# Attention and two expert layers on one core: output copies at the front of the half, two copies moved to ScalarE, values loaded ahead of stores

### Which function is being tuned?

```
scores = (1 / sqrt(64)) * q @ k.T
scores = where(block(i) >= block(j), scores, -1e9)        # blocks of 64 positions
attn   = exp(scores - max(scores))
attn   = attn / (sum(attn) + 1e-9)
x      = attn @ v                                          # (2304, 512) once the heads are joined

h = x @ w_in;  x = (h * tanh(softplus(h))) @ w_out                         # 512 -> 2048 -> 512
xn = x / sqrt(mean(x * x) + 1e-6) * rms_g
out = (silu(xn @ w_gate) * (xn @ w_val)) @ w_out2                          # 512 -> 1536 -> 512
```

### What does the change do?

Six things are changed in the attention loop. The copy of the value products out of bank 7 (`x_out`) now stands ahead of the transposes' copies on VectorE. The first half of tile 3 is transposed into bank 7, once that copy has ended, and no longer into the ring; it no longer waits for `pt24_out`, for which the second half now waits, while the wait for `pt4_out` is gone. ScalarE and no longer VectorE copies that first half out. ScalarE also copies tile 4's outputs (`x_last_out`). With nine uses left, each has a fixed bank of 4, 5 and 6. The sync engine issues the loads of the next values ahead of the stores of the finished pair.

```diff
-        (PV4, QUERIES, PT1, PT0_TAILS, KEYS, PT2A_4B, PT4A, PT2B, PT3A, PT3B), USES = range(10), 10
-        def ring(g, use):
-            return 4 + (USES * g + use) % 3
+        PV4, QUERIES, PT1, PT0_TAILS, KEYS, PT2A_4B, PT4A, PT2B, PT3B = (4 + i % 3 for i in range(9))
...
# sync engine
                 if g >= 2:
-                    store_pair(g - 2)
                     if g < PAIRS:
                         load_v(g)
+                    store_pair(g - 2)
...
# ScalarE
+            def x_last_out(g):
+                act.wait_ge(pv_end, g + 1)
+                need(act, x_end_stored[g % 2], 16 * (g // 2))
+                act.activation(x_end[g % 2][:], ps[:, PV4, 0:64], ACT.Copy).then_inc(x_last, 1)
...
                 exp_item(g, 0)
+                if g >= 2:
+                    x_last_out(g - 2)
                 if g + 1 < PAIRS:
                     queries_out(g + 1)
...
                 exp_item(g, 3)
+                act.wait_ge(pt3a_ps, g + 1)
+                act.activation(pT32[:, 0, :, 1], blocks(PVB, 4), ACT.Copy).then_inc(pt3a_out, 1)
                 act.wait_ge(pt3b_ps, g + 1)
-                act.activation(pT32[:, 1, :, 1], blocks(ring(g, PT3B), 4), ACT.Copy).then_inc(pt3b_out, 1)
+                act.activation(pT32[:, 1, :, 1], blocks(PT3B, 4), ACT.Copy).then_inc(pt3b_out, 1)
...
# VectorE
-            def probT3_out(g):
-                dve.wait_ge(pt3a_ps, g + 1)
-                dve.tensor_copy(pT32[:, 0, :, 1], blocks(ring(g, PT3A), 4)).then_inc(pt3a_out, 1)
...
                     normalise_last(g - 1)
-                if g >= 2:
-                    x_last_out(g - 2)
                 if last:
                     probT1_out(g - 1)
...
                     row_max(g, 3)
+                if last:
+                    x_out(g - 1)
                 probT24_out(g)
                 if cur:
                     if last:
                         probT4_out(g - 1)
                     probT2_out(g)
-                    probT3_out(g)
-                if last:
-                    x_out(g - 1)
...
# TensorE
                 if last:
                     pe.wait_ge(v_in[(g - 1) % 2], 48 * ((g - 1) // 2 + 1))
-                    need(pe, x_summed, g - 1)
                     pe.wait_ge(pt24_out, g)
...
+                    need(pe, x_summed, g)
+                    probT(g, 3, 0, PVB, 0).then_inc(pt3a_ps, 1)
                     pe.wait_ge(pt24_out, g + 1)
-                    probT(g, 3, 0, ring(g, PT3A), 0).then_inc(pt3a_ps, 1)
-                    need(pe, pt4_out, g)
-                    probT(g, 3, 1, ring(g, PT3B), 0).then_inc(pt3b_ps, 1)
+                    probT(g, 3, 1, PT3B, 0).then_inc(pt3b_ps, 1)
```

More of the change, by code:

```diff
@@ L201, in build @@
         PVB = 7
-        (PV4, QUERIES, PT1, PT0_TAILS, KEYS, PT2A_4B, PT4A, PT2B, PT3A, PT3B), USES = range(10), 10
-        def ring(g, use):
-            return 4 + (USES * g + use) % 3
+        PV4, QUERIES, PT1, PT0_TAILS, KEYS, PT2A_4B, PT4A, PT2B, PT3B = (4 + i % 3 for i in range(9))
         def key_bank(g):
-            return ring(g - 1, KEYS) if g else ring(-1, PT1)
+            return KEYS if g else PT1
         inverses = prob4[:, S:S + 8]
@@ L587, in queries_out @@
                 act.wait_ge(q_ps, g + 1)
-                act.activation(qT[g % 2][:, 0:512], ps[:, ring(g - 1, QUERIES)], ACT.Copy, scale=0.125)\
+                act.activation(qT[g % 2][:, 0:512], ps[:, QUERIES], ACT.Copy, scale=0.125)\
                     .then_inc(q_out, 1)
@@ L608, in _ @@
                 exp_item(g, 3)
+                act.wait_ge(pt3a_ps, g + 1)
+                act.activation(pT32[:, 0, :, 1], blocks(PVB, 4), ACT.Copy).then_inc(pt3a_out, 1)
                 act.wait_ge(pt3b_ps, g + 1)
-                act.activation(pT32[:, 1, :, 1], blocks(ring(g, PT3B), 4), ACT.Copy).then_inc(pt3b_out, 1)
+                act.activation(pT32[:, 1, :, 1], blocks(PT3B, 4), ACT.Copy).then_inc(pt3b_out, 1)
+            x_last_out(PAIRS - 2)
             act.wait_ge(pt4_ps, PAIRS)
-            act.activation(pT4[:], blocks(ring(PAIRS, KEYS), 4), ACT.Copy).then_inc(pt4_out, 1)
+            act.activation(pT4[:], blocks(KEYS, 4), ACT.Copy).then_inc(pt4_out, 1)
+            x_last_out(PAIRS - 1)
             def guess_both(q):
@@ L869, in probT1_out @@
                 dve.wait_ge(pt1_ps, g + 1)
-                src = ps[:, ring(g + 1, PT1)].rearrange("p (h a b) -> p h a b", h=2, b=P)
+                src = ps[:, PT1].rearrange("p (h a b) -> p h a b", h=2, b=P)
                 dve.tensor_copy(pT10[:, :, :, 1], src).then_inc(pt1_out, 1)
@@ L879, in probT0_out @@
                     dve.wait_ge(pt24_ps, PAIRS + 1)
-                dve.tensor_copy(pT10[:, :, 0, 0], blocks(ring(g + 1, PT0_TAILS), 2)).then_inc(pt0_out, 1)
+                dve.tensor_copy(pT10[:, :, 0, 0], blocks(PT0_TAILS, 2)).then_inc(pt0_out, 1)
             def probT24_out(g):
@@ L886, in probT24_out @@
                 if g == PAIRS:
-                    dve.tensor_copy(pT4_last, ps[:, ring(g, PT0_TAILS), 2 * P:3 * P]).then_inc(pt24_out, 1)
+                    dve.tensor_copy(pT4_last, ps[:, PT0_TAILS, 2 * P:3 * P]).then_inc(pt24_out, 1)
                     return
                 n = 4 if g else 3
-                dve.tensor_copy(pT32[:, 0, 0:n, 0], blocks(ring(g, PT2A_4B), n)).then_inc(pt24_out, 1)
+                dve.tensor_copy(pT32[:, 0, 0:n, 0], blocks(PT2A_4B, n)).then_inc(pt24_out, 1)
             def probT4_out(g):
                 dve.wait_ge(pt4_ps, g + 1)
-                dve.tensor_copy(pT4[:], blocks(ring(g + 1, PT4A), 4)).then_inc(pt4_out, 1)
+                dve.tensor_copy(pT4[:], blocks(PT4A, 4)).then_inc(pt4_out, 1)
             def probT2_out(g):
                 dve.wait_ge(pt2_ps, g + 1)
-                dve.tensor_copy(pT32[:, 1, 0:3, 0], blocks(ring(g, PT2B), 3)).then_inc(pt2_out, 1)
-            def probT3_out(g):
-                dve.wait_ge(pt3a_ps, g + 1)
-                dve.tensor_copy(pT32[:, 0, :, 1], blocks(ring(g, PT3A), 4)).then_inc(pt3a_out, 1)
+                dve.tensor_copy(pT32[:, 1, 0:3, 0], blocks(PT2B, 3)).then_inc(pt2_out, 1)
             def tails_out(g):
                 dve.wait_ge(tail_ps, g + 1)
-                bank = ring(g - 1, PT0_TAILS)
+                bank = PT0_TAILS
                 dve.tensor_scalar(qT[g % 2][:, 512:S], ps[:, bank, 256:320], 0.125, None, ALU.mult)
@@ L914, in x_out @@
                 dve.tensor_copy(x_sum[g % 2][:], ps[:, PVB]).then_inc(x_summed, 1)
[L916 to L920, removed]
             tails_out(0)
@@ L946, in _ @@
                     probT2_out(g)
-                    probT3_out(g)
-                if last:
-                    x_out(g - 1)
-            x_last_out(PAIRS - 1)
             def block_low(s, i):
@@ L1168, in queries @@
                 for t in range(4):
-                    tr = pe.transpose(ps[:, ring(g - 1, QUERIES), P * t:P * t + P], raw_q[g % 2][:, t], ident[:])
+                    tr = pe.transpose(ps[:, QUERIES, P * t:P * t + P], raw_q[g % 2][:, t], ident[:])
                 tr.then_inc(q_ps, 1)
             def tails(g):
-                bank = ring(g - 1, PT0_TAILS)
+                bank = PT0_TAILS
+                need(pe, tail_out, g)
                 pe.transpose(ps[:, bank, 256:384], raw_q[g % 2][:, 4], ident[:])
@@ L1231, in pv_last @@
                         rhs = pT4[:, j] if j < 4 else pT4_last
-                        mm = pe.matmul(ps[64 * p:64 * p + 64, ring(g + 2, PV4), 0:64], raw_v[g % 2][:, j, p, :],
+                        mm = pe.matmul(ps[64 * p:64 * p + 64, PV4, 0:64], raw_v[g % 2][:, j, p, :],
                                        rhs[:, 64 * p:64 * p + 64], start=j == 0, stop=j == 4, skip_group_check=True)
@@ L1419, in _ @@
                     pe.wait_ge(exp_done, 4 * g - 1)
-                    probT(g - 1, 1, 0, ring(g, PT1), 0)
-                    probT(g - 1, 1, 1, ring(g, PT1), 256).then_inc(pt1_ps, 1)
+                    probT(g - 1, 1, 0, PT1, 0)
+                    probT(g - 1, 1, 1, PT1, 256).then_inc(pt1_ps, 1)
                     need(pe, x_last, g - 1)
-                    probT(g - 1, 0, 0, ring(g, PT0_TAILS), 0)
-                    probT(g - 1, 0, 1, ring(g, PT0_TAILS), 128).then_inc(pt0_ps, 1)
+                    probT(g - 1, 0, 0, PT0_TAILS, 0)
+                    probT(g - 1, 0, 1, PT0_TAILS, 128).then_inc(pt0_ps, 1)
                 if more:
@@ L1432, in _ @@
                 else:
-                    last_rows(g - 1, ring(g, PT0_TAILS), 256, ring(g, KEYS))
+                    last_rows(g - 1, PT0_TAILS, 256, KEYS)
                     fifth_product(0)
@@ L1443, in _ @@
                     pe.wait_ge(exp_done, 4 * g + 2)
-                    tr = probT(g, 2, 0, ring(g, PT2A_4B), 0)
+                    tr = probT(g, 2, 0, PT2A_4B, 0)
                     if last:
-                        last_rows(g - 1, ring(g, PT2A_4B), 384, ring(g, PT4A))
+                        last_rows(g - 1, PT2A_4B, 384, PT4A)
                     else:
@@ L1450, in _ @@
```

(8 more changed lines are left out.)

### What does the profiler show before the change?

One profiled execution on the slowest core, in us unless ns is written; L12 is line 12 of the kernel. 1 busy time (PEld: TensorE's weight loads), 2 busy tenths in 40 slices (PEclk: granted clock), 3 DMA queues, 4 the chain that ended last, 5 costly groups with the idle time before them and its releaser, 6 DMA issues.

```text
span 953.4 us, 16909 instructions
## 1 busy us (share of the span) xinstructions
PE 936.6 (98%) x6126; PEld 851.6 (89%) x6126; DVE 645.7 (68%) x966; ACT 545.5 (57%) x996; POOL 282.0 (30%) x280
## 2 busy tenths in 40 slices
PE   8999999999999999999999999999999999999997
PEld 5666666589999999999999999998899988999986
DVE  4787888866557475565857648778769768676543
ACT  4566555557644575445865456656567555665433
POOL 0133315634600165001650016550046620254100
PEclk9999999999999999999999999999999999999999
DMA  6365655436221542215322153331262321433022
GB/s 125 94 170 131 150 127 141 107 113 201 69 67 45 177 133 67 68 44 195 115 67 67 45 190 87 100 88 56 65 200 79 89 67 45 133 87 98 17 66 67
DMA packets 157887, 96.58 MB, mean 101 GB/s; under 512 B 65264, under 2 KB 141168, under 8 KB 157808
## 3 DMA queue, kind: packets, MB, share of 16 engines
q1 hardware_dynamic: 156464, 94.96, 34.5%
q10 hardware_dynamic: 1344, 0.56, 0.3%
HBM read 81.27 MB, written 14.22 MB: 100 GB/s over the span
## 4 chain that ended last, share of the span: by engine, by line
PE 82%; DVE 6%; ACT 3%; issue 3%; DMA 3%; SPq 2%; POOL 1%; ACTq 0%; DVEq 0%; POOLq 0%
PE ps L1242 36%; PE ps L1353 19%; PE ps L1365 12%; PE ps L1215 3%; PE ps L1223 3%; PE ps L1209 3%; PE ps L1197 2%; DMA wop<-in_moe_w_in 1%; PE ps L1169 1%; DVE wHL L966 1%; PE ps L1182 1%; PE ps L1232 1%; ACT wHL L639 1%; DVE uHL L1072 1%; SPq L328 1%
## 5 line engine op out<-in xcount | busy, mean ns | idle before, releaser
L1242 PE MATMUL ps<-xt,wHL 128*128 128x384 f32 x1440 | 255.2, 326 | 0.9 <-ACT u L688 0.9
L1242 PEld LDWEIGHTS ps<-xt,wHL 128*128 128x128 f32 x1440 | 237.0, 189 | 1.6 <-ACT u L688 1.5
L1242 PE MATMUL ps<-xb,wHL 128*128 128x384 f32 x1080 | 199.0, 327 | 1.1 <-DVE col L1038 0.7
L490 POOL TENSOR_TENSOR wop<-wop 128x256 f32<-128x256 f32 x60 | 56.1, 936 | 461.8 <-DMA wop<-in_moe_w_val 231.7
L1353 PE MATMUL ps<-uHL,wo 128*128 128x384 f32 x1152 | 189.2, 326 | 0.3 <-DVE uHL L1072 0.2
L1353 PEld LDWEIGHTS ps<-uHL,wo 128*128 128x128 f32 x1152 | 187.2, 189 | 1.4 <-issue 0.9
L1242 PEld LDWEIGHTS ps<-xb,wHL 128*128 128x128 f32 x1080 | 178.6, 189 | 4.7 <-DVE col L1038 4.4
L1072 DVE TENSOR_TENSOR uHL<-u,uHL 128x768 fp32r<-128x768 f32 x84 | 80.7, 960 | 101.0 <-ACT uHL L736 101.0
L736 ACT ACTIVATE uHL<-u 128x768 fp32r<-128x768 f32 x84 | 70.6, 840 | 137.1 <-PE ps L1353 75.0
L1365 PE MATMUL ps<-wo,uHL 128*128 128x512 f32 x648 | 141.7, 380 | 0.4 <-DVE uHL L1072 0.3
L1365 PEld LDWEIGHTS ps<-wo,uHL 128*128 128x128 f32 x648 | 122.0, 189 | 18.7 <-DVE uHL L1072 1.8
(11 more groups left out here) (126 smaller groups left out, 1173.1 us busy)
## 6 DMA issues: line engine op xcount, KB each, us to landing
wo_raw<-in_moe_w_out SPq DMA_DIRECT2D x84, 256.0 KB, 2.7
wop<-in_moe_w_in SPq DMA_DIRECT2D x48, 256.0 KB, 3.2
wop<-in_moe_w_gate SPq DMA_DIRECT2D x36, 256.0 KB, 3.4
wop<-in_moe_w_val SPq DMA_DIRECT2D x36, 256.0 KB, 3.2
xr<-x_scratch SPq DMA_DIRECT2D x12, 384.0 KB, 4.6
x_scratch<-x2sb SPq DMA_DIRECT2D x6, 768.0 KB, 3.3
xr<-x_scratch SPq DMA_DIRECT2D x6, 768.0 KB, 6.7
out_x<-osb SPq DMA_DIRECT2D x17, 256.0 KB, 3.1
```

Of the source, the lines that this page charges most:

```text
L490: pool.tensor_tensor(w[:, 2], w[:, 5], w[:, 6], ALU.add).then_inc(w_sum, 1)
L1242: mm = pe.matmul(ps[:, bank, 0:N], wHL[n % 2][:, k, b, i * P:(i + 1) * P], alternate(x[:, a, i]), start=start and i == 0 and m == 0, stop= ...
```

### How long did it take before?

| what | before |
|---|---|
| time, median of 3 | 956.39 us (956.29 to 956.42) |
| profiled execution: time, span | 955.15 us, 953.4 us |
| TensorE (PE) busy | 936.6 us, 98% |
| VectorE (DVE) busy | 645.7 us, 68% |
| ScalarE (ACT) busy | 545.5 us, 57% |
| GpSimd (POOL) busy | 282.0 us, 30% |
| chain that ended last | PE 82%, DVE 6%, ACT 3%, issue 3%, DMA 3% |
| busy PE, DVE, ACT from 121.97 to 134.20 us | 12.19, 9.91, 7.25 us |
| busy PE, DVE, ACT from 109.75 to 121.97 us | 11.70, 10.51, 6.70 us |

### Did it help?

The kernel needs nearly the same time, 0.47% less.

| | time, median (lowest to highest) | ratio to the kernel before, 95% interval |
|---|---|---|
| before, 7 runs | 956.39 us (954.66 to 957.41) | |
| changed, 7 runs beside it | 950.09 us (949.67 to 954.70) | 0.9953 (0.9935 to 0.9970) |
| changed again, 6 runs, with a before of 955.03 us | 949.59 us (947.69 to 950.86) | 0.9941 (0.9921 to 0.9962) |

The change makes the kernel faster by 0.5 to 0.6%. The profiled execution of the first set is the longest of its seven (954.70 us, span 952.6 us), so the trace shown here has losses that the median has not; a second trace of the same kernel (span 948.7 us) is used beside it.

What follows compares the result with a forecast made beforehand. TensorE was taken to bound the attention loop, losing short waits for PSUM copies and values. Saving 5.6 us at the transposes plus 2.6 us of other waits gave 8.2 us and 948.2 us, range 945.0 to 952.5.

Steps and rivals of the forecast that it cites:

- the gap on VectorE that the output copy would fill: Attention round: VectorE idle from 121.12 to 121.74 us; bank 7's copy starts there, saving 0.37 us a round, 5.6 us over 15.
- ScalarE would have room for them: Attention round: ScalarE, busy 7.3 of 12.2 us, takes copies of 0.60 and about 0.2 us; no wait expected at tile 3.
- the allowance for everything else: Attention loop: 2.6 us counted of 4.0 us for late values and the wait for tile 4's output copy.
- VectorE's relief: Attention round: VectorE loses about 0.9 us of work a round, which helps the rounds where it is late.
- new small waits may appear: Attention loop: the reason given for counting only 2.6 us of the 4.0 us of further waits.
- the waits for tile 4's outputs: TensorE in the attention loop: waiting for tile 4's output copy cost 1.2 us and should mostly go.
- the waits for values that the prediction counted on: TensorE in the attention loop: late values cost 2.8 us; should mostly go, their loads no longer behind a store awaiting GpSimd.
- the gain would reach the end: Layers behind the attention: bound by TensorE, so the gain, 8.2 us in all, should reach the end.
- The rival: Path of exponentials and copies: ScalarE's 0.8 us stands whole, 12 us over 15 rounds, about 963 us; slower by over 0.2%: 0.05.

### Why was the prediction right, and where a term was off?

**The main cause.** TensorE no longer waits for copies while it transposes tiles 2 and 3. The copy of the value products now starts in a gap that VectorE had in every round, and it frees bank 7 for tile 3's first half in time. These eleven transposes took 1.60 us in each round and take 1.20 us now, and an undisturbed round fell from 11.54 to 11.14 us. Over 15 rounds that is 0.40 x 15 = 6.0 us. The prediction had put it at 0.37 us a round, 5.6 us in all, and had seen the gap on VectorE that the output copy would fill; that step was right.

**It is the order and the bank, not the load of VectorE.** With both moved copies put back on VectorE the kernel took 950.04 us and kept the round of 11.14 us. With only the copies moved and the old order it took 954.14 us and kept 11.54 us. So moving the copies is worth about 1.5 us alone and nothing that can be measured on top of the new order. In the traces the moved copies pay in the disturbed rounds (13 rounds took 148.01 us with them and 149.18 us with both back on VectorE) and cost at the end of the attention (5.08 and 4.21 us). That ScalarE would have room for them, so that no wait would come of it, was right for tile 3: TensorE never waited for ScalarE's two copies of it. It was not right for tile 4's outputs: TensorE waited 1.9 us for ScalarE's copy of them in one trace of the changed kernel (0.9 us in the other), where it had waited 1.2 us for VectorE's before, and at the end that copy held up ScalarE's next one.

**The step that was mis-sized** is the allowance for everything else. The prediction counted 2.6 us more from waits for values, for tile 4's outputs and from VectorE's relief, and came to 8.2 us in all and 948.2 us. Measured were 956.39 - 950.09 = 6.3 us in one set and 955.03 - 949.59 = 5.4 us in another; 950.09 us lies inside the range of 945.0 to 952.5 us. In a trace of the changed kernel without losses of clock (an execution of 950.86 us, its span 948.7 us) the sum can be followed, from the first round's tile 4 transpose (28.44 us before, 28.07 now) to the first weight products behind the attention (202.66 and 198.09):

| stretch | before | changed | difference |
|---|---|---|---|
| 13 rounds | 153.60 us | 148.01 us | -5.59 us, of it 13 x 0.40 = 5.20 |
| next round | 11.28 us | 10.99 us | -0.29 us |
| to the last tile 4 transpose | 6.34 us | 5.94 us | -0.40 us |
| from there to the weight products | 3.00 us | 5.08 us | +2.08 us |
| sum | 174.22 us | 170.02 us | -4.20 us |

The spans differ by 4.7 us (953.4 and 948.7 us); the rest lies ahead of the first row (0.37 us) and behind the last (0.1 us).

- The new wait at the end, 2.08 us, was allowed for only in general ("new small waits may appear"), not seen in the diff. In the last round VectorE now copies the outputs ahead of a block of tile 4 that has long been ready, and ScalarE's first copy of the next layer stands behind the copy of tile 4's outputs. With these two put back in order the stretch took 3.00 us again. ScalarE's copy alone accounts for 0.87 us of it: with both copies moved and the old order the stretch took 3.87 us.
- The other waits gave 0.39 us in the 13 rounds instead of 2.6 us in all. Beyond 13 undisturbed rounds the kernel before had lost 3.60 us, 2.92 of it in two rounds with late values and 0.68 in the round with the long GpSimd instructions. The changed kernel lost 3.22 us, 1.91 in one round with late values and 1.31 in the GpSimd round. So late values cost a third less, and the waits for tile 4's outputs, which the prediction had counted on the side of the gain, cost more. Values were fetched ahead of the store, but in the round that also loads the layer's weights they stood behind those, and TensorE waited 2.61 us in one trace and 1.85 us in the other, at one place. With the values ahead of the weights too and the last round put right, the kernel took 947.06 us, 2.5 us less than the changed kernel beside it, and the stretch of the table fell to 166.33 us (27.84 to 194.17), 7.89 us less than before. So the waits for values that the prediction counted on were there to be had; the change as made did not remove them. TensorE still waited 2.1 us for tile 4's outputs in that kernel.

**That the gain would reach the end** was right for the change. From the first weight products to the end of the span it is 750.7 us before and 750.6 us in the changed kernel's trace of the table; it is 751.2 us in the kernel with the values ahead of the weights. It doesn't hold for every small gain: with only the last round put right this part took 752.5 us in its trace, and the time, 949.86 us, was not measurably below the changed kernel's.

**The rival**, that ScalarE's added 0.8 us would stand whole in the path and the time be 963 us, is refuted: undisturbed rounds fell by 0.40 us. What there is of it stands in one or two rounds, where ScalarE's copy of tile 4's outputs comes behind late exponentials, and at the end.

**What stays open** is, first, how the 0.40 us divides between the earlier output copy and bank 7, as neither was tried without the other. Open is also what the loads' place ahead of the store is worth: with the store first again the median was 952.03 us, but its interval (0.9950 to 0.9988) overlaps that of the changed kernel, and its one wait for values was 2.4 us, only one round earlier. The spread of the changed kernel's executions, 947.69 to 954.70 us, is explained in part: in the longest one two falls of TensorE's clock took 3.4 of the 3.9 us by which its span is longer than the other trace's. For the executions without a trace it stays open.

### What carries over to other kernels?

When a busy engine waits a few tenths of a microsecond in every round for copies that free its banks, look for a bank whose copy can start in a gap that the copying engine already has, and let the next writes go there; moving copies to another engine removes no such wait while the order stays (here the round kept its 11.54 us). A reordering that is right for the steady round must be read again for the last round, where the usual work is missing and the engine stands in front of its late operand with a ready one behind it. A load moved ahead of one blocker may still stand behind the next, so follow its queue in the very rounds where the wait was.

### What did the runs show of the hardware that was not expected?

A short VectorE instruction was held until a long GpSimd one ended. In a timeline of the changed kernel, 105 to 117 us (the execution of 954.70 us, span 952.6 us):

```profile
108.25 3.44 POOL L498 TENSOR_TENSOR xb<-xr,xb 128x1536 fp32r<-128x1536 f32 x1
...
108.75 2.98 DVE L861 TENSOR_SCALAR rowsum_eps<-rowsum 128x8 f32<-128x8 f32 x1
```

An operation on eight columns took 2.98 us and ended 0.04 us after GpSimd's did (111.73 and 111.69 us); elsewhere it takes 0.17 us (154.48 us in the same trace). The kernel before reached the same instruction later, at 112.38 us, and spent 1.54 us in it. So a VectorE that is ahead can lose its lead in that round: it took 12.22 us before (0.68 over 11.54) and 12.45 us in the changed kernel's other trace (1.31 over 11.14), where TensorE waits for tile 4's outputs behind the late exponentials. How much is lost differs: with only the last round put right, which leaves this round as it is, the instruction took 2.04 us and the round 11.39 us (105.96 to 117.35). The Trainium skill, page "SBUF — State Buffer", section "SBUF: two separate sides", says that a VectorE instruction in a mode that uses two ports, or with two inputs in SBUF, and a GpSimd instruction share a pair of ports as an exclusive lock, which whichever starts first has for its whole instruction. If the small instruction is of that kind, which no run here tests, it waits by that rule until GpSimd's ends; the trace agrees with that, with the 0.04 us above.

TensorE's clock fell twice in the same trace. The windows read (us, then busy us of each engine, granted clock, DMA share, GB/s):

```profile
core 0: us, PE busy (x) PEld busy (x) DVE busy (x) ACT busy (x) POOL busy (x), PEclk, DMA share, GB/s
...
165.00:170.00 5.00, 2.39 (x19) 1.04 (x17) 4.90 (x9) 2.52 (x8) 4.92 (x2) 1.00 0.88 239
170.00:175.00 5.00, 5.00 (x46) 3.84 (x47) 1.16 (x1) 0.83 (x4) 1.48 (x2) 0.66 0.18 53
...
195.00:200.00 5.00, 3.34 (x41) 2.59 (x39) 1.91 (x4) 1.22 (x4) 3.57 (x5) 1.00 0.19 61
200.00:205.00 5.00, 4.87 (x20) 4.90 (x21) 2.25 (x3) 4.29 (x6) 0.47 (x1) 0.66 0.23 67
```

Both falls, to 0.66 of 2.4 GHz as the mean of 5 us, so part of the time at 1.2 GHz, come behind a stretch in which TensorE had stood still in part. The second cost 1.68 us: from the first weight products to the eighteen matmuls that follow it took 6.79 us (200.13 to 206.92), and 5.11 us in the other trace at full clock (198.09 to 203.20). The first cost about as much: that round took 15.49 us (163.62 to 179.11) against 13.05 in the other trace, and its wait was 0.76 us longer (2.61 and 1.85 us), which leaves 1.68 us. The other trace has standstills at the same places, the first of them shorter and the second about as long (TensorE busy 3.15 us from 165 to 170 us and 3.21 us from 195 to 200 us), and no fall, so one execution can pay for a wait twice and another once. In the kernel with the stores ahead of the loads again, the granted clock was 0.66 from 155 to 160 us, in which its wait of 2.4 us for values ended (TensorE's weight loads begin again at 155.84 us).
